# Attention, routed experts and a gated projection on one core: operands laid out turned, one copy of the powers, three rows folded together, scores by 64-row products

## The edit

Some work moves out of the kernel: its operands are laid out in another order before the launch (no arithmetic is done on them).

- **w3** comes turned and in blocks, so `turn_row`, the identity and the copies from banks are gone; ScalarE and VectorE split each half row straight from `w3_raw`, which now holds all eight rows. There are four buffers (`ROWS = 4`) and three result banks. The first three rows are folded together: for each of the eight pieces of w_out, three products for each of the three rows. Rows 3 to 7 follow one at a time.
- **q and k** come turned, with the 64 rows of two heads above each other. `qz` and its zeros are gone. Scores are eight products of 64 rows and 128 columns: even heads use rows 0 to 63 and go to bank 2, odd ones use rows 64 to 127 and go to bank 3, in turn.
- **k and v** come with the tokens of a chunk in reverse order. With this the mask can be read from one copy of the powers (partition p reads from offset p), so `pow_scratch` has 8 rows instead of 1,024. k comes twice (turned, and by tokens for the update).
- The outputs alternate between banks 0 and 1, the state's update has bank 7. The outputs of a chunk are issued half by half (all even heads, then all odd ones), since the mask now makes one half at a time. TensorE's order in a chunk: outputs, scores of the next, from the state, update. VectorE masks before it makes `xl`. The loops over batches are written out. kT, q, k and v have two slots each.
- Weights w1 and w2 come in blocks, so that a unit is 2 KB in one piece in each partition instead of four of 512 bytes.

The diff, cut to what the text speaks of:

```diff
-    ROWS = 2
+    ROWS = 4
+    TOGETHER = 3
...
-        pow_d = nc.dram_tensor("pow_scratch", [H, P, ROW + 1], F32, kind="Internal").ap()
+        pow_d = nc.dram_tensor("pow_scratch", [H, ROW], F32, kind="Internal").ap()
...
-            sp.dma_start(pow_d[:, :, 0:ROW], pw_pad[:, :].unsqueeze(1).to_broadcast([H, P, ROW])).then_inc(pow_out, 16)
+            sp.dma_start(pow_d[:, :], pw_pad[:, :]).then_inc(pow_out, 16)
             sp.wait_ge(pow_out, 16)
...
-            head = P * (ROW + 1)
-            sp.dma_start(decay[:, :, :], bass.AP(pow_d.tensor, P - 1, [[ROW, P], [head, H], [1, P]])
+            sp.dma_start(decay[:, :, :], bass.AP(pow_d.tensor, 0, [[1, P], [ROW, H], [1, P]])
                          ).then_inc(tables_in, 16)
             for r in range(2):
                 sp.dma_start(q_pow[r * D:(r + 1) * D, :, :],
-                             bass.AP(pow_d.tensor, r * head + P, [[0, D], [2 * head, HP], [1, P]])
+                             bass.AP(pow_d.tensor, r * ROW + P, [[0, D], [2 * ROW, HP], [1, P]])
                              ).then_inc(tables_in, 16)
+            sp.wait_ge(route_out, 16)
+            sp.dma_start(pb[0], bass.AP(route_d.tensor, 0, [[0, P], [1, CW]])).then_inc(pb_ld[0], 16)
...
+            for i in range(2, NCH):
+                sp.wait_ge(scored, 2 * (i - 1))
+                load_chunk(i, "kT")
+                sp.wait_ge(q_scaled, scalings(i - 2))
+                load_chunk(i, "q")
+                if i % NT < NT - 1:
+                    sp.wait_ge(k_decayed, updates(i - 2))
...
+            def mask(i):
+                for r in range(2):
+                    dve.wait_ge(scored, 2 * i + r + 1)
+                    nc.vector.tensor_tensor(probs[:, :, :].rearrange("p (a r) i -> p r a i", r=2)[:, r, :, :],
+                                            ps[2 + r][:, :].rearrange("p (a i) -> p a i", a=HP),
+                                            decay[:, :, :].rearrange("p (a r) i -> p r a i", r=2)[:, r, :, :],
+                                            ALU.mult).then_inc(probs_ready, 1)
...
-            def scores(b, n):
-                pe.wait_ge(qk_copied, b * NT + n + 1)
-                for p in range(HP):
-                    last = mm(ps[2 + p // 2][:, (p % 2) * 2 * P:(p % 2 + 1) * 2 * P],
-                              kT[:, p, :], qz[:, p, :, :], start=True, stop=True)
-                    if p % 2:
-                        last.then_inc(scored, 1)
...
+            def scores(i):
+                s = i % 2
+                pe.wait_ge(kT_ld[s], 16 * (i // 2 + 1))
+                pe.wait_ge(qT_ld[s], 16 * (i // 2 + 1))
+                for p in range(HP):
+                    for r in range(2):
+                        rows = slice(r * D, (r + 1) * D)
+                        last = mm(ps[2 + r][:, p * P:(p + 1) * P], kT[rows, s, p, :], qT_in[rows, s, p, :],
+                                  start=True, stop=True)
...
-                    for h in range(H):
-                        if h % HP == 0:
-                            pe.wait_ge(probs_ready, 2 * (b * NT + n) + h // HP + 1)
-                        p, r = divmod(h, 2)
-                        rows = slice(r * D, (r + 1) * D)
-                        last = mm(ps[4][rows, p * P:(p + 1) * P], v_in[:, n % 3, h * D:(h + 1) * D],
-                                  probs[:, h, :], start=p == 0, stop=n == 0, skip_group_check=True)
...
+            def outputs(i):
+                n = i % NT
+                bank = out_bank(i)
+                if i >= 2:
+                    pe.wait_ge(att_lo, i - 1)
+                pe.wait_ge(v_ld[i % 2], 16 * (i // 2 + 1))
+                for r in range(2):
+                    pe.wait_ge(probs_ready, 2 * i + r + 1)
+                    rows = slice(r * D, (r + 1) * D)
+                    for p in range(HP):
+                        h = 2 * p + r
+                        last = mm(bank[rows, p * P:(p + 1) * P], v_in[:, i % 2, h * D:(h + 1) * D],
+                                  probs[:, h, :], start=p == 0, stop=n == 0, skip_group_check=True)
+                return last
...
+            for m in range(FT):
+                for row in range(TOGETHER):
+                    fold_step(row, m)
+            for row in range(TOGETHER, FT):
+                pe.wait_ge(fold_lo, row - TOGETHER + 1)
                 for m in range(FT):
-                    if halves and m == FT // 2:
-                        pe.wait_ge(w3_half, 16)
-                    last = nc.tensor.transpose(ps[2 * j + m // 4][:, (m % 4) * P:(m % 4 + 1) * P],
-                                               w3_raw[:, j, m * P:(m + 1) * P], ident[:, :])
-                    if m % 4 == 3:
-                        last.then_inc(row_turned, 1)
...
+            for i in range(NCH):
+                n = i % NT
+                last = outputs(i)
+                if n == 0:
+                    last.then_inc(attended, 1)
+                if i < NCH - 1:
+                    scores(i + 1)
+                if n >= 1:
+                    from_state(i).then_inc(attended, 1)
+                if n < NT - 1:
+                    update(i)
```

More of the change, by code:

```diff
@@ L215, in _, with k_loads, decays @@
+        def k_loads(i):
+            return sum(j % NT < NT - 1 for j in range(i % 2, i + 1, 2))
+        def decays(i):
+            b, n = divmod(i, NT)
+            return b * (NT - 2) + min(n, NT - 2)
         @block.sync
         def _(sp):
[L217 to L223 removed]
@@ L446, in _, with row_high @@
[L446 to L455 removed]
+            def row_high(row, half):
+                act.wait_ge(w3_in[row][half], 16)
+                cols = slice(half * F // 2, (half + 1) * F // 2)
+                copy(w3h[:, row % ROWS, cols], w3_raw[:, row, cols]).then_inc(row_hi, 1)
@@ L456, in unit_high @@
+            for r in range(FT - ROWS, FT):
+                fold_high(r)
             def unit_high(kind, f, slot, loads):
@@ L819, in _, with fold_step @@
-            turn(0, 0)
-            fold(FT - 1, 1, lambda: scores(0, 0))
-            with pe.Fori(0, B - 1) as b:
-                attention(b, False)
-            attention(B - 1, True)
+            def fold_step(row, m):
+                if m % 4 == 0:
+                    pe.wait_ge(row_lo, row_count(row, m // 4))
+                pe.wait_ge(wo_lo, m + 1)
+                ms = slice(m * P, (m + 1) * P)
+                for i, (x, y) in enumerate(split3((w3h[:, row % ROWS, ms], w3l[:, row % ROWS, ms]),
+                                                  (dnh[:, m, :], dnl[:, m, :]))):
+                    last = mm(fold_bank(row)[:, :], x, y, start=m == 0 and i == 0, stop=m == FT - 1 and i == 2)
+                if m == FT - 1:
+                    last.then_inc(fold_done, 1)
@@ new lines, in from_state, with update @@
+            def from_state(i):
+                pe.wait_ge(q_scaled, scalings(i))
+                pe.wait_ge(state_ready, updates(i - 1))
+                for p in range(HP):
+                    last = mm(out_bank(i)[:, p * P:(p + 1) * P], state[:, p, :, :], qs[:, i % 2, p, :],
+                              start=False, stop=True, skip_group_check=True)
+                return last
+            def update(i):
+                pe.wait_ge(k_decayed, updates(i))
+                for h in range(H):
+                    p, r = divmod(h, 2)
+                    last = mm(kv_bank[r * D:(r + 1) * D, p * D:(p + 1) * D], k_dec[:, h, :],
+                              v_in[:, i % 2, h * D:(h + 1) * D], start=True, stop=True)
+                last.then_inc(kv_done, 1)
```

496 lines of the change are left out of this document (230 added, 266 removed).

## The computation

```python
for b in range(nb):                                   # blocks of 64 tokens in the reference
    intra = np.einsum('bhic,bhjc->bhij', qb, kb) * Dmask[None]      # Dmask = lam**(i-j), i >= j
    intra = np.einsum('bhij,bhjd->bhid', intra, vb)
    inter = np.einsum('bhid,bhde->bhie', qb * lam_pow[None], kv_state)
    out[:, :, sl] = intra + inter
    kv_state = lam_block[None, :, None, None] * kv_state + np.einsum('bhsd,bhse->bhde', kb_dec, vb)

for e in range(E):                                    # 4 experts, 512 -> 1024 -> 512
    h = np.maximum(x @ w1[e], 0.0)
    out += p[:, e:e + 1] * (h @ w2[e])

a = x @ w1; b = x @ w2                                # 512 -> 1024
h = a * b @ w3                                        # 1024 -> 1024
return (h @ w_out).astype(np.float32)                 # 1024 -> 512
```

## Baseline

| | us |
|---|---|
| median of the runs | 868.25 |
| span of the profiled execution, first to last instruction | 866.9 |
| so around the span, taking the profiled execution as one of the median | 1.35 |
| TensorE busy with products | 849.0 (98%) |
| VectorE, ScalarE, GpSimd busy | 270.9, 186.4, 159.2 |
| first product of the fold, first outputs of the attention, first expert product | 7.06, 72.08, 134.15 |

### Profiler output for the unedited kernel

How to read it: one execution, slowest core, us unless ns; L and a number is a source line. 1 busy time by engine, 2 the same in 40 slices (tenths; PEclk the granted TensorE clock), 3 DMA queues, 4 the chain that set the end, 5 groups by cost and what they waited for, 6 DMA issues and landing times.

```text
span 866.9 us, 10303 instructions
## 1 busy us (share of the span) xinstructions
PE 849.0 (98%) x4048; PEld 693.7 (80%) x4048; DVE 270.9 (31%) x414; ACT 186.4 (22%) x317; POOL 159.2 (18%) x238
## 2 busy tenths in 40 slices
PE   7996999999999999999999999999999999999998
PEld 5885888888888888888888888888888888888886
DVE  4224564232323232323232323242423212211212
ACT  4233552111232111122111132121233111111111
POOL 7704474000242000143000143000043100000000
PEclk9997999999999999999999999999999999999999
DMA  8646855000123000123000123000020000100101
GB/s 268 183 48 152 214 124 158 0 13 1 38 72 110 0 12 0 36 73 109 0 12 0 28 81 97 13 1 0 13 85 1 0 1 1 48 0 0 49 0 49
DMA packets 76580, 45.28 MB, mean 52 GB/s; under 512 B 40072, under 2 KB 67208, under 8 KB 76552
## 3 DMA queue, kind: packets, MB, share of 16 engines
q1 hardware_dynamic: 76392, 44.86, 19.0%
q10 hardware_dynamic: 160, 0.02, 0.0%
HBM read 40.66 MB, written 4.22 MB: 52 GB/s over the span
## 4 chain that ended last, share of the span: by engine, by line
PE 90%; POOL 4%; DMA 3%; issue 1%; DVE 1%; ACT 0%; SPq 0%; POOLq 0%; DVEq 0%
PE bank L833 45%; PE bank L851 10%; PE bank L856 10%; PE bank L852 10%; DMA pow_scratch<-pw_pad 3%; PE bank L916 2%; PE bank L915 2%; PE bank L920 2%; PE bank L776 2%; PE bank L797 1%; PE bank L803 1%; POOL part L373 1%; POOL err L374 1%; PE bank L763 1%; PE bank L815 1%
## 5 line engine op out<-in xcount | busy, mean ns | idle before, releaser
L833 PE MATMUL bank<-xh,uph 128*128 128x512 f32 (+1 forms) x480 | 187.6, 391 | 0.0
L833 PE MATMUL bank<-xh,upl 128*128 128x512 f32 (+1 forms) x480 | 187.3, 390 | 0.0
L833 PE MATMUL bank<-xl,uph 128*128 128x512 f32 (+1 forms) x480 | 187.3, 390 | 0.0
L429 ACT ACTIVATE hidh<-hid 128x512 fp32r<-128x512 f32 x120 | 75.8, 632 | 492.1 <-DVE hid L648 425.5
L648 DVE SCALAR_TENSOR_TENSOR hid<-bank,pb 128x512 f32<-128x512 f32 x96 | 66.3, 691 | 293.7 <-PE bank L833 292.0
L851 PE MATMUL bank<-hidh,dnh 128*128 128x512 f32 x384 | 152.5, 397 | 0.0
L852 PE MATMUL bank<-hidh,dnl 128*128 128x512 f32 x384 | 150.0, 391 | 0.0
L389 POOL TENSOR_TENSOR upl<-raw,uph 128x512 fp32r<-128x512 f32 (+1 forms) x40 | 51.6, 1290 | 438.9 <-ACT uph L429 438.9
L547 DVE TENSOR_TENSOR hidl<-hid,hidh 128x512 fp32r<-128x512 f32 x120 | 83.9, 700 | 83.7 <-ACT hidh L429 83.7
L833 PEld LDWEIGHTS bank<-xh,uph 128*128 128x128 f32 x480 | 90.1, 188 | 20.3
L833 PEld LDWEIGHTS bank<-xl,uph 128*128 128x128 f32 x480 | 90.1, 188 | 19.8
(11 more groups left out here) (90 smaller groups left out, 719.5 us busy)
## 6 DMA issues: line engine op xcount, KB each, us to landing
raw<-in_moe_w SPq DMA_DIRECT2D x80, 256.0 KB, 3.1
w_raw<-in_moe_w SPq DMA_DIRECT2D x7, 512.0 KB, 3.9
q_in<-in_q SPq DMA_DIRECT2D x12, 256.0 KB, 3.9
k_in<-in_k SPq DMA_DIRECT2D x12, 256.0 KB, 4.0
v_in<-in_v SPq DMA_DIRECT2D x12, 256.0 KB, 3.0
pb<-route_scratch SPq DMA_DIRECT2D x12, 256.0 KB, 3.3
out<-fin SPq DMA_DIRECT2D x12, 256.0 KB, 2.1
wo_raw<-in_moe_w_out SPq DMA_DIRECT2D x3, 512.0 KB, 7.3
```

The lines of the kernel that those rows point to most:

```text
L429: return nc.scalar.activation(dst, src, ACT.Copy)
L833: last = mm(bank[:, :], x, y, start=kt == 0 and i == 0, stop=kt == KT - 1 and i == 2)
```

## A guess before measuring

TensorE bounds it; the first expert product's start decides. Fold end 54.4 + attention 52.5 = 106.9, 27.2 us before 134.15; span 866.9 - 27.2 = 839.7, plus 1.35: 841 us, own range 838 to 845, with rivals 834 to 852.

## On the chip

Faster: a run takes 2.9% less time than it did.

The changed kernel takes 842.88 us (median of 4 runs, 841.89 to 845.65) against 868.27 us (4 runs, 868.02 to 868.73): a ratio of 0.9714, 95% interval 0.9697 to 0.973, 25.4 us less. A later group of runs gave 842.87 us (5 runs, 842.28 to 843.85) and the same 0.9714 (0.9701 to 0.9727). The first profile of it is of the slowest of its runs (845.65), the second of the fastest run of the later group (842.28). Where the two differ I show the second and call it so.

A forecast was written before the change was run, and what follows sets the result against it.

The forecast's parts named there:

- scores did not cost 1.88: Rival on attention's scores: 64-row products don't run side by side, scores take 1.88 us a chunk, total 849.5; chance 0.18.
- the reads took 5.4 us and not 35: Rival on the table reads: reading one 8 KB copy is slow, 34.8 us instead of 5, total 867 or more; chance 0.03.
- loads cost 2.3 us, not 9: Rival on attention's loads: v lands at 5.3 us, chunks last 5.5 instead of 4.6, +9, total 850; chance 0.13.
- the rival's 1.02: Rival on attention's outputs: they stay cheap in the new order, 1.02 us a chunk, total 836; chance 0.14.
- Two of the signs: Named signs: no TensorE wait between fold and attention; wrong if TensorE waits for v_in or k_in in the chain.
- The end: From the first expert product on: edits to units of w1 and w2 cost nothing, since TensorE hides them.
- The fold: Folding w3 into w_out: 64 transposes go, clock rises at 11.5, fold ends at 54.4, 17.7 us sooner than 72.08.
- The table: Tables of powers before attention: GpSimd's chain unchanged, write 3 us, reads 5, tables at 51 (50 to 54), stall goes.
- a miss of 2 or 3 us: Cover for late tables: half a row of fold, 2.7 us, stands between scores(0) and the first outputs.
- Scores: Attention's scores per chunk: 64-row halves pair, 8 x 0.108 + 0.15 for the change of form = 1.02 us, before 1.73.
- Outputs: Attention's outputs per chunk: half by half no neighbours pair, 16 x 0.109 + 0.15 for the change of form = 1.89 us.
- Waits in the attention: Attention's waits: late masks 0.5 us in chunks 0 and 6, k_dec 1.2 in chunks 3 and 9; loads covered at the median.

The follow-up runs named there:

- e3: Changed kernel with VectorE taking the whole value of w3's split from a zeroed PSUM bank instead of SBUF (low parts wrong, same work): 839.62 us, ratio 0.9674.
- e6: Changed kernel with scores written half by half, eight products of the upper 64 rows, then eight of the lower, instead of in turn: 847.11 us, ratio 0.9761.
- e7: Changed kernel with every score product over all 128 rows instead of 64, same size, order and number of products: 847.78 us, ratio 0.9759.
- e5: Changed kernel with outputs head by head again, column halves in turn, both masks waited for first: 842.98 us, ratio 0.971.
- e9: e4 plus two edits: first mask waits for decay only; chunks 2 to 5 have one unit of weights each: 842.89 us, ratio 0.9711.
- e4: Changed kernel with three slots instead of two for kT and qT, their loads issued one chunk earlier: 841.44 us, ratio 0.9687.
- e10: e9 plus ScalarE copying w3's half rows, from the fourth piece on, into a PSUM bank from which VectorE subtracts: 842.0 us, ratio 0.9697.
- e11: e10 with outputs head by head in turn: 840.55 us, ratio 0.9681.
- e8: Changed kernel with rows of w3 folded one by one from the first row on, instead of the first three together: 843.89 us, ratio 0.9714.

## Looking back

### Why the prediction held, step by step

The time was 842.9, 1.9 above the forecast and inside its own range of 838 to 845. No rival came about: scores did not cost 1.88, the reads took 5.4 us and not 35, and loads cost 2.3 us, not 9. The outputs came to 1.41, halfway between the forecast's 1.89 and the rival's 1.02. Two of the signs that the prediction named went against it: TensorE did wait between fold and attention, and it waited for v_in (0.3 us). That the number held so well is in part luck, as the steps show. Against the second profile (span 840.5):

- **The end.** Right: 733.0 us from the first expert product on (107.51 to 840.5), 732.8 before.
- **The fold.** Predicted end 54.4, measured 53.5 (outputs start at 53.01 in e3, where nothing holds them). Of the 0.9, some 0.7 is the earlier rise of the clock, 9.9 instead of 11.5 (1.6 us in which a product takes 0.23 instead of 0.43); in the first profile the rise came at 11.3. That the fold rests on the shared rows is not borne out: row by row is as fast.
- **The table.** The write 3 predicted, 1.3 measured; the reads 5 predicted, 5.4 measured from the end of the write to q_pow's landing (1.2 until the last read is issued, then 4.26). But "GpSimd's chain of powers is unchanged" failed: 46.7 us instead of 39.9, because VectorE's splits now have two inputs in SBUF (e3, shown). Tables at 55.3 instead of 51, a stall of 2.7 where none was predicted: with the fold 0.9 sooner, the outputs start at 56.24, 1.8 late. This is the one step that failed in its mechanism. The cover for "a miss of 2 or 3 us" was not enough: the tables came 4.3 us later than 51.
- **Scores.** Mechanism right: row halves pair (e6, e7). Size 1.09, predicted 1.02; the drain costs 0.2, not 0.15.
- **Outputs.** Mis-sized: 1.36 to 1.41, predicted 1.89. Two terms are off. The rule "no two neighbours can pair" was read too strictly off: TensorE reaches some three passes ahead, 13 slots, not 16 (0.33 us). And the 0.15 for a change of form is not paid here, since in the new order the update stands ahead of the outputs. With the scores' excess a regular chunk is 4.17 us, and 8 of them are 8 x (4.6 - 4.17) = 3.4 us less.
- **Waits in the attention.** k_dec was foreseen at 1.2, in chunks 3 and 9, and took 1.7 there (2.2 in the first profile). Of the masks 0.5 was foreseen and 0.3 measured. qT_in, v_in and the state, 2.6 together, were not foreseen. So the waits are 4.6 where 1.7 were predicted, 2.9 more. TensorE's own blocks make 46.7 us instead of 50.8, 4.1 less. Together: 51.3 us of attention (56.24 to 107.51), 52.5 predicted.

So two errors of opposite sign cancel in part: +1.8 at the start of the outputs, -1.2 in the attention, and 0.2 in the end make a span 0.8 us above the 839.7 of the forecast. Without the slower chain of powers the time is that of e3, 839.6, or 1.4 below the forecast. The rest of the miss lies in the step from span to time. The median run of the second group has a span of 841.0, 0.5 above that of the profiled one, and 1.87 us around it, where 1.35 were taken. That 1.35 set the profiled execution of the kernel before against the median of other runs; where a run has both its span and its time, 1.6 us lie around the kernel before.

The first profile is 3.3 us longer than the second. Its outputs start 0.6 later, and it has 4.5 us of waits for qT_in instead of 2.0.

### What to carry to other kernels

Where several chains meet at one point, work out each chain's arrival after the change and take the latest; the gain of an edit alone says little (10.3 and 1.7 us alone, 25.4 together). An edit that changes where an engine reads from (PSUM to SBUF) can slow another engine whose code is the same: here GpSimd's small instructions beside VectorE's with two inputs in SBUF, 6.5 us of one chain. When a wait is taken out of a chain that four engines and a load queue share, look up who is next and what stands at the chain's end before counting the gain: e5 gave back 5 of 6 us at the waits behind it, most of it at the next load, and e9 gained 3.9 us and gave back 4.5 at the end.

Compare blocks that stand in the same place: a block behind a wait takes 0.2 us more than the same block in steady flow (1.59 against 1.41).

### What the runs showed of the hardware that I had not expected

- A GpSimd instruction on 8x8 numbers takes 0.19 us by itself and 0.52 to 0.65 us beside VectorE's 128x512 differences of two SBUF tiles; with one of the two inputs in PSUM even 8x16 numbers take 0.21.
- TensorE starts products for the other half of the columns (or rows) while some three of the first half are still to come: 13 slots of 0.11 us for 8 + 8 half-sized products, 8 when they alternate, 16 when they are of full height.
- A change of the array's shape between two blocks costs 0.2 us (1.09 against 0.89 for the same eight products).
- Behind a wait of 2.0 us at the start of the outputs the granted clock was 0.57 (e4), behind one of 2.7 us at the same place 1.00 (second profile); behind the 2.6 us ahead of the experts it was 0.62 from 106.5 to 111 us in e9, 0.50 from 107 to 113 in e10 and 0.61 from 103.3 to 110 in e11.
- At the start of the fold, with products in an unbroken row from 5.9 us on, their distance fell from 0.43 to 0.23 us at 9.0 us in one run (e8) and at 11.3 in another (first profile); with a gap of 0.5 us ahead of 7.9 it fell at 13.6 (e10). The column of the granted clock shows none of this.
